# Last stage of an attention, experts and gated-MLP kernel: spatial tail stacked on 128 rows, the output rows' tails of two batches in one product, another order on entry, and unread products

**Profile.** How to read it: one execution, slowest core, us unless ns; L and a number is a source line. 1 busy time by engine, 2 the same in 40 slices (tenths; PEclk the granted TensorE clock), 3 DMA queues, 4 the chain that set the end, 5 groups by cost and what they waited for, 6 DMA issues and landing times. The chain is left out here.

```text
span 949.9 us, 17152 instructions
## 1 busy us (share of the span) xinstructions
PE 903.1 (95%) x5916; PEld 696.8 (73%) x5916; DVE 696.5 (73%) x1384; ACT 568.0 (60%) x902; POOL 183.3 (19%) x189
## 2 busy tenths in 40 slices
PE   5999999999999985999999999999879999999998
PEld 2666666666666664888888888888659889788796
DVE  5988789878978837999999999999437544445443
ACT  3766666666666643999899899899425122131130
POOL 2311113211211103122221212222105022040100
PEclk9999999999999986999999999999969999999999
DMA  4322322322321445125543455301060020110101
GB/s 120 89 70 57 90 67 59 107 70 57 107 63 52 129 162 211 34 59 194 188 177 125 140 208 215 120 32 41 0 220 1 23 77 1 63 38 7 44 1 51
DMA packets 42808, 84.72 MB, mean 89 GB/s; under 512 B 7212, under 2 KB 15660, under 8 KB 42480
## 3 DMA queue, kind: packets, MB, share of 16 engines
q1 hardware_dynamic: 37504, 71.98, 23.8%
q0 software_dynamic: 4080, 9.71, 3.0%
q10 hardware_dynamic: 1152, 2.10, 0.7%
HBM read 71.44 MB, written 15.99 MB: 92 GB/s over the span
## 5 line engine op out<-in xcount | busy, mean ns | idle before, releaser
L434 ACT COPY probs_t<-banks 128x512 f32<-128x512 f32 (+1 forms) x192 | 104.5, 559 | 80.8 <-PE banks L538 63.5
L676 DVE TENSOR_REDUCE max_tau<-banks 128x1 f32<-128x576 f32 x144 | 107.9, 749 | 36.0 <-PE banks L480 28.8
L1256 DVE TENSOR_TENSOR up_low<-w,up_high 128x1024 fp32r<-128x1024 f32 x100 | 119.0, 1223 | 10.3 <-ACT up_high L1161 7.8
L1260 DVE TENSOR_TENSOR down_low<-w,down_high 128x1024 fp32r<-128x1024 f32 x100 | 117.8, 1219 | 8.3 <-ACT down_high L1183 7.9
L388 ACT ACTIVATE w<-banks,max_tau 128x576 f32<-128x576 f32 x144 | 107.3, 745 | 24.7 <-DVE max_tau L676 23.7
L1183 ACT CAST down_high<-w 128x1024 fp32r x100 | 105.1, 1053 | 23.1 <-PE banks L1319 23.1
L1161 ACT CAST up_high<-w 128x1024 fp32r (+1 forms) x100 | 104.0, 1052 | 12.3 <-PE banks L1319 11.6
L569 PE MATMUL banks<-probs_t,v_pair 128*64 128x144 f32 x1280 | 91.9, 291 | 0.7 <-ACT probs_t L434 0.7
L1317 PE MATMUL banks<-down_high,hidden_t_high 128*128 128x512 f32 x200 | 83.3, 416 | 1.3 <-ACT y_slot L1195 1.3
L1317 PE MATMUL banks<-up_high,x_slot_t_high 128*128 128x512 f32 x200 | 81.6, 408 | 2.5 <-DVE x_slot_t_low L1264 2.5
L569 PEld LDWEIGHTS banks<-probs_t,v_pair 128*64 128x64 f32 x1280 | 75.6, 137 | 11.0 <-issue 9.7
(11 more groups left out here) (231 smaller groups left out, 1982.9 us busy)
## 6 DMA issues: line engine op xcount, KB each, us to landing
w<-in_w SPq DMA_DIRECT2D x16, 2048.0 KB, 9.0
w<-in_q SPq DMA_DIRECT2D x32, 288.0 KB, 4.2
v_pair<-in_v SPq DMA_DIRECT2D x16, 256.0 KB, 2.7
x_rows_dram<-w SPq DMA_DIRECT2D x4, 1024.0 KB, 4.5
out<-y SPq DMA_DIRECT2D x8, 512.0 KB, 2.8
w<-in_k SPq DMA_DIRECT2D x8, 432.0 KB, 5.7
k_buf<-in_k SPq DMA_DIRECT2D x8, 432.0 KB, 4.9
y<-y_rows_dram SPq DMA_DIRECT2D x3, 1024.0 KB, 5.6
```

The costliest lines, as they stand in the source:

```text
L434: nc.scalar.copy(out, src).then_inc(evacuated, 1)
L676: nc.vector.tensor_reduce(max_tau[:, n % 4, 0:1], scores(n), AX_XY, ALU.max, negate=True).then_inc(maxed, 1)
L1256: nc.vector.tensor_tensor(up_parts[1][j][:], raw_up(e, j), up_parts[0][j][:].bitcast(F32), ALU.subtract).then_inc(up_low, 1)
L1260: nc.vector.tensor_tensor(down_parts[1][j][:], raw_down(e, j), down_parts[0][j][:].bitcast(F32), ALU.subtract).then_inc(down_low, 1)
```

**Timings so far.**

| | us |
|---|---|
| median of 3 runs | 949.86 |
| the profiled execution's own time | 951.61 |
| span of its profile | 949.9 |
| PE busy | 903.1 (95%) |
| DVE busy | 696.5 (73%) |
| ACT busy | 568.0 (60%) |
| POOL busy | 183.3 (19%) |

**Computes.**

```python
def _moe2_ref(x, w_in, g_ln, w_sg, b_sg, w_out):      # x: 4 x 576 x 512
    h = x @ w_in                                      # 512 x 1024
    c = np.float32(np.sqrt(2.0 / np.pi))
    h = 0.5 * h * (1.0 + np.tanh(c * (h + 0.044715 * h ** 3)))
    d_ff = h.shape[-1]
    u, v = (h[..., :d_ff // 2], h[..., d_ff // 2:])
    mu = np.mean(v, axis=-1, keepdims=True)
    var = np.mean((v - mu) ** 2, axis=-1, keepdims=True)
    v_n = (v - mu) / np.sqrt(var + 1e-06) * g_ln
    v_s = np.einsum('ts,bsd->btd', w_sg, v_n) + b_sg[None, :, None]
    gated = u * v_s
    return (x + gated @ w_out).astype(np.float32)
```

**Patch.**

- The tail of `y` is written twice, side by side, into the transposed `y`, so `v` of the tail has its 64 rows twice on 128 partitions. The high part of the first 64 and the low part of the other 64 make one operand of 128 rows; the tail's rows of `w_sg` are stored twice too. Two matmuls of 128 rows then stand for the tail's three of 64.
- An odd batch writes the gated tail behind that of the even batch before it (columns 512 to 639), and one output row group of 128 serves both. An even batch has four row groups, an odd one five. The tails' `y` has a tile of its own, scaled by GpSimd, loaded and stored as two pieces of 64 rows.
- On entry every tile has a bank of its own, VectorE scales two tiles ahead, and the first `v` groups stand between the transposes, with the products of the high part first.
- 14 matmuls whose results nobody reads stand behind the experts' last product, and 14 more ahead of the first transpose of the last stage.

The core of the diff:

```diff
--- before.py
+++ after.py
@@ experts, behind the last slot @@
         down(SLOTS - 1, 1)
+        for _ in range(UNREAD):
+
+            nc.tensor.matmul(banks[:, 7, :], hidden_t[0][:, 0, :], down_parts[0][0][:, 0, :], start=True, stop=True)
+
+
+UNREAD = 14
@@ gmlp @@
-    y_t = [sb(f"y_t_{part}", [P, DC, S], F32R) for part in ("high", "low")]
+    y_t = [sb(f"y_t_{part}", [P, DC, S + TAIL], F32R) for part in ("high", "low")]
     v = sb("v", [P, QT, G])
-    v_parts = [sb(f"v_{part}", [P, QT, G], F32R) for part in ("high", "low")]
+    v_parts = [sb("v_high", [P, QT, G], F32R), sb("v_low", [P, FULL, G], F32R)]
+    y_tails = sb("y_tails", [P, D])
+    prob_tails = sb("prob_tails", [P, B // 2])
-    gated_parts = [sb(f"gated_{part}", [P, DC, S], F32R) for part in ("high", "low")]
+    gated_parts = [sb(f"gated_{part}", [P, DC, S + TAIL], F32R) for part in ("high", "low")]
-    def y_bank(t):
-
+    def y_bank(b, t):
+
+        if b == 0:
+            return banks[:, 2 + t, :]
         return ps_a[:, t % 2, :] if t % 4 < 2 else ps_v[:, t % 2, :]
+
+    def y_part(part, t):
+
+        if t < FULL:
+            return y_t[part][:, :, P * t:P * t + P]
+        return y_t[part][:, :, FULL * P:S + TAIL].rearrange("p c (n q) -> p c n q", n=2)
+
+    def turned_y(b, t):
+
+        r = rows(t)
+        cols = y_bank(b, t)[:, 0:DC * r].rearrange("p (c q) -> p c q", q=r)
+        return cols if t < FULL else cols.unsqueeze(2).to_broadcast([P, DC, 2, TAIL])
+
+    def row_no(b, t):
+
+        return (2 * FULL + 1) * (b // 2) + FULL * (b % 2) + t
+
+    def rows_of(b):
+
+        return FULL + b % 2
+
+    def gated_pieces(b, cols):
+
+        if b % 2 == 0 or cols.stop < S:
+            return [(cols, cols)]
+        return [(slice(cols.start, FULL * P), slice(cols.start, FULL * P)), (slice(FULL * P, S), slice(S, S + TAIL))]
@@ SyncE @@
+        def load_tails(pair):
+            for n in range(2):
+                own = slice(TAIL * n, TAIL * n + TAIL)
+                sp.dma_start(y_tails[own, :], batch_rows(io["y_rows"], 2 * pair + n, FULL * P, TAIL)).then_inc(tails_loaded, 16)
+
         load(1)
+        for n in range(2):
+            for pair in range(B // 2):
+                at = QT * (2 * pair + n) + FULL
+                sp.dma_start(prob_tails[TAIL * n:TAIL * n + TAIL, pair:pair + 1], prob[0:TAIL, at:at + 1]).then_inc(probs_loaded, 16)
+        load_tails(0)
...
+            if par == 1:
+                sp.wait_ge(row_out, row_no(b, QT))
+                for n in range(2):
+                    sp.dma_start(batch_rows(io["out"], b - 1 + n, FULL * P, TAIL), y_tails[TAIL * n:TAIL * n + TAIL, :]).then_inc(tails_stored, 16)
...
@@ GpSimd @@
+            if b % 2 == 0:
+                pool.wait_ge(tails_loaded, 16 * (b + 2))
+                pool.wait_ge(probs_loaded, 16 * B)
+                nc.gpsimd.tensor_scalar(y_tails[:], y_tails[:], prob_tails[:, b // 2:b // 2 + 1], None, ALU.mult).then_inc(tails_scaled, 1)
@@ ScalarE @@
-            nc.scalar.copy(y_t[0][:, :, P * t:P * t + r], y_bank(t)[:, 0:DC * r].rearrange("p (c q) -> p c q", q=r)).then_inc(y_high_done, 1)
+            nc.scalar.copy(y_part(0, t), turned_y(b, t)).then_inc(y_high_done, 1)
...
-                nc.scalar.copy(gated_parts[0][:, c, cols], u_t[:, c, cols]).then_inc(gated_high_done, 1)
+                for own, out in gated_pieces(b, cols):
+                    last = nc.scalar.copy(gated_parts[0][:, c, out], u_t[:, c, own])
+                last.then_inc(gated_high_done, 1)
@@ VectorE @@
-            nc.vector.tensor_tensor(v_parts[1][0:r, t, :], v[0:r, t, :], v_parts[0][0:r, t, :].bitcast(F32), ALU.subtract).then_inc(v_split, 1)
+            if t < FULL:
+                low, part = v_parts[1][:, t, :], slice(0, P)
+            else:
+
+                low, part = v_parts[0][TAIL:P, t, :], slice(TAIL, P)
+            nc.vector.tensor_tensor(low, v[part, t, :], v_parts[0][part, t, :].bitcast(F32), ALU.subtract).then_inc(v_split, 1)
...
-            nc.vector.tensor_tensor(gated_parts[1][:, c, cols], u_t[:, c, cols], gated_parts[0][:, c, cols].bitcast(F32),
-                                    ALU.subtract).then_inc(gated_split, 1)
+            for own, out in gated_pieces(b, cols):
+                last = nc.vector.tensor_tensor(gated_parts[1][:, c, out], u_t[:, c, own], gated_parts[0][:, c, out].bitcast(F32), ALU.subtract)
+            last.then_inc(gated_split, 1)
-        for t in range(QT):
-            r = rows(t)
-            dve.wait_ge(first_loaded[t], 16)
-            nc.vector.tensor_scalar(y[0][0:r, t, :], y[0][0:r, t, :], prob[0:r, t:t + 1], None, ALU.mult).then_inc(y_scaled, 1)
-            if t > 0:
-                y_low(0, t - 1)
-        y_low(0, QT - 1)
+            n = row_no(b, t)
+            dve.wait_ge(row_done, n + 1)
+            if t == FULL:
+                dve.wait_ge(tails_scaled, b // 2 + 1)
+            kept = y[b % 2][:, t, :] if t < FULL else y_tails[:]
+            nc.vector.tensor_tensor(kept, ps_r[:, n % 2, :], kept, ALU.add).then_inc(row_out, 1)
+
+        for t in range(QT + 2):
+            if t < QT:
+                r = rows(t)
+                dve.wait_ge(first_loaded[t], 16)
+                nc.vector.tensor_scalar(y[0][0:r, t, :], y[0][0:r, t, :], prob[0:r, t:t + 1], None, ALU.mult).then_inc(y_scaled, 1)
+            if t >= 2:
+                y_low(0, t - 2)
...
@@ TensorE @@
-            elif t == 4:
+            elif b > 0:
                 pe.wait_ge(y_split, QT * b + 1)
             pe.wait_ge(y_scaled, QT * b + t + 1)
             for c in range(DC):
-                last = nc.tensor.transpose(y_bank(t)[:, c * r:c * r + r], y[b % 2][0:r, t, P * c:P * c + P], ident[0:r, 0:r])
+                last = nc.tensor.transpose(y_bank(b, t)[:, c * r:c * r + r], y[b % 2][0:r, t, P * c:P * c + P], ident[0:r, 0:r])
         def row(b, t):
-            r = rows(t)
-            pe.wait_ge(gated_split, V_ITEMS * b + halves_for(t))
-            if QT * b + t >= 2:
-                pe.wait_ge(row_out, QT * b + t - (1 if t >= 2 else 0) if t >= 2 else QT * b)
+
+            n = row_no(b, t)
+            pe.wait_ge(gated_split, V_ITEMS * b + (halves_for(t) if t < FULL else V_ITEMS))
+            if n >= 2:
+                pe.wait_ge(row_out, n - 1)
             for c in range(DC):
-                last = product(ps_r[0:r, t % 2, :], lambda p: gated_parts[p][:, c, P * t:P * t + r],
+                last = product(ps_r[:, n % 2, :], lambda p: gated_parts[p][:, c, P * t:P * t + P],
                                lambda p: w_out[p][:, c, :], c == 0, c == DC - 1)
             last.then_inc(row_done, 1)
 
-        for t in range(QT):
-            turn_y(0, t)
+        def rows_of_v(b, t):
+
+            at = A_ITEMS * b
+            out = ps_a[:, (t + 1) % 2, 0:G]
+            if t >= 2:
+                pe.wait_ge(a_out, at + t - 1)
+
+            def part(a, w, first, last):
+                return nc.tensor.matmul(out, y_t[a][:, c, P * t:P * t + P], w_in[w][:, c, G:2 * G], start=first, stop=last)
+
+            pe.wait_ge(y_high_done, QT * b + t + 1)
+            for c in range(DC):
+                part(0, 0, c == 0, False)
+                part(0, 1, False, False)
+            pe.wait_ge(y_split, QT * b + t + 1)
+            for c in range(DC):
+                last = part(1, 0, False, c == DC - 1)
+            last.then_inc(a_done, 1)
+
+        for _ in range(UNREAD):
+
+            nc.tensor.matmul(banks[:, 7, :], w_in[0][:, 0, 0:P], w_in[0][:, 1, 0:512], start=True, stop=True)
+        turn_y(0, 0)
+        turn_y(0, 1)
         for b in range(B):
             at = A_ITEMS * b
             for t in range(QT):
-                r = rows(t)
-
-                pe.wait_ge(y_split, QT * b + (2 if t == 0 else QT))
-                if t >= 2:
-                    pe.wait_ge(a_out, at + t - 1)
-                for c in range(DC):
-                    last = product(ps_a[0:r, (t + 1) % 2, 0:G], lambda p: y_t[p][:, c, P * t:P * t + r],
-                                   lambda p: w_in[p][:, c, G:2 * G], c == 0, c == DC - 1)
-                last.then_inc(a_done, 1)
+                if b > 0 and t == 0:
+                    pe.wait_ge(y_split, QT * b + 2)
+                if b > 0 and t == 1:
+                    pe.wait_ge(y_split, QT * b + QT)
+                rows_of_v(b, t)
+                if b == 0:
+                    for n in ((2, 3), (4,), (), (), ())[t]:
+                        turn_y(0, n)
+            if b == 0:
+                pe.wait_ge(y_split, QT)
             for c in range(DC):
                 for half in range(2):
                     n = QT + 2 * c + half
@@ -1693,13 +1776,17 @@
 
                     pe.wait_ge(biased, V_ITEMS * b + i - 1)
                 for t in range(QT):
-                    r = rows(t)
                     if i == 0:
                         pe.wait_ge(v_split, QT * b + t + 1)
                     if b == 0 and i == 0:
                         pe.wait_ge(w_split, t + 1)
```

(57 more changed lines are left out.)

10 lines of the change are left out of this document (4 added, 6 removed).

**Outcome.** Run time went down by 2.9%.

The changed kernel takes 922.17 us (median of 4 runs, 919.19 to 925.79) against 949.99 us of the kernel before on the same chip: a ratio of 0.9705, 95% interval [0.9663, 0.9747]. The profiled execution took 924.04 us with a span of 922.3 us. PE is busy for 882.9 us (96%), DVE for 694.9 us (75%), ACT for 570.0 us (62%), POOL for 186.5 us (20%).

What follows compares the result with a forecast made beforehand. TensorE was taken as the bound of the last stage, waiting only on entry. Savings of 16.4 + 5.6 + 4.6 - 0.8 = 25.8 us gave 949.9 - 25.8 = 924.1 us, range 920.5 to 929.0.

Steps and rivals of the forecast that it cites:

- The spatial tail: Spatial product of the last stage: 14 equal products take 1.87 us an item instead of 2.38, saving 16.4 us over 32 items.
- The forecast's own product: Spatial product: 0.51 us saved an item x 32 items, given as 16.4 us.
- VectorE would keep up: Spatial items: VectorE idles 1.13 us of each, so should manage 1.87 us; split pieces in odd batches add perhaps 0.15 us.
- The forecast's strongest way to a slower kernel: Last stage: VectorE limits items to 2.5 us, low-clock unread products delay entry 6 us, about 954 us; chance of slower 0.01.
- The output rows' tails: Output rows: twelve products of a 64-column tail take 2.80 us; two of four tails go, saving 5.6 us.
- The entry: Start of the last stage: earlier first product near 695.3 us and clock kept up, less transposes and activation wait, save 4.6 us.
- a separate credit of 2 us: Entry of the last stage: unread products keep the clock up, about 2 us, counted within the 4.6 us saved.
- The unread products' own cost: Behind the experts: 14 x 0.23 = 3.3 us of unread products may reach 0.3 us past the next stage's possible start.
- The second store: End of the kernel: a second tail store costs about 0.5 us.

**Why the prediction was right.**

The forecast was 924.1 us (range 920.5 to 929.0), a gain of 25.8 us from a span of 949.9 us; measured were 922.17 us and a span of 922.3 us. The main cause is the spatial product: with the tail on 128 rows an item takes 1.85 us instead of 2.38 us, and putting the 64 rows back cost 16.7 us over 32 items. TensorE was the bound in the whole stage, so all that it no longer did came off the end: behind the entry the waits view of the changed kernel shows no wait of TensorE at all, and the two parts put back one by one, the 64 rows and twelve row products, cost within 0.3 us what they had been forecast to save.

- **The spatial tail, forecast at 16.4 us.** Measured 16.7 us. (The forecast's own product, 32 x 0.51 us, is 16.3 us; a slip of no weight.) It was read from two gaps of 0.22 to 0.24 us around the three products of 64 rows. Most of the gain is in these gaps and not in the product saved: a third tail product on 128 rows cost only 4.2 us, which leaves 12.5 us for 64 changes between 128 and 64 rows, 0.2 us each. The Trainium skill, TensorEngine Tiling (Array Packing), Key Properties, says "Mode switching requires drain"; by that rule the trace agrees, though it shows the gaps and not the drain: the product behind each change starts 0.22 or 0.23 us after the one before instead of 0.13 us, and the one behind it 0.24 or 0.23 us later.
- **VectorE would keep up.** It did, by its waits: 1.13 us of waiting for TensorE in each item became 0.59 us, 0.55 us behind work in two pieces. The forecast's strongest way to a slower kernel, items of 2.5 us set by VectorE, did not come near: VectorE has 0.55 us or more left in an item of 1.85 us.
- **The output rows' tails, forecast at 5.6 us.** Twelve products put back into each of batches 0 and 2 cost 5.6 us. The twelve of a tail took 2.80 us before, 0.23 us each as in a group of 128 columns, and no wait stood hidden behind it.
- **The entry, forecast at 4.6 us.** Measured 5.35 us, in a way that was half understood. The transposes between the products cost 1.3 us and the third group waited 1.2 us for an activation queued behind another copy, both as forecast. The excess is the first product: it came 4.8 us after the first load of `y` instead of 5.8 us. But the clock was booked as a separate credit of 2 us, as if it came by the unread products alone. Without the unread products the entry grew by 4.2 us, of which 2.8 us can be read as slower transposes and products and 1.4 us as a later landing of the second tile of `y`. With the unread products kept and the old order put back it grew by 4.9 us. The order alone gives 1.0 us, the unread products alone 0.3 us, both 5.2 us, each against a second trace of the kernel before (26.53 us). As a difference of the two kernels the forecast's sum is sound: ten products ran at the lower clock before and none after, and with the measured start of the first product (4.8 us after the first load instead of 10.8 us) its terms give 6.0 - 1.3 - 1.2 + 2.0 = 5.5 us. What it did not see is that the 2 us hang on the new order, and most of what the new order gives on the unread products.
- **Why they only pay together.** In the old order the transposes wait for VectorE between each other, and with the unread products ahead of them TensorE is busy 0.72, 0.88 and 1.11 us of three stretches of 2 us, and the granted clock falls from 1.00 to 0.50 (2.4 to 1.2 GHz) 1 us ahead of the first product. Without the unread products it is at 0.50 before the first transpose. Either way the first products meet the lower clock. In the new order, products fill the time between transposes, but without the unread ones they start at the lower clock: twelve take 5.07 us instead of 2.78 us. The Trainium skill, TensorE: Matmul & The Clock Gate, What's actually happening, says that the clock depends on how busy TensorE has been recently; the traces agree, and show besides that a stretch with sparse transposes loses the clock too, not idleness alone (whether for the gaps or for the transposes themselves is open).
- **The unread products' own cost, forecast at 0.3 us.** Measured none: from the last experts product to the first load of `y` are 4.31 us without them and 4.32 us with them. Both groups together gave the shortest entry: with only those at entry it is 2.5 us longer, these run at 0.41 us each and hold the first transpose back by 2.7 us; with only those behind the experts it is 2.25 us longer, and the clock is down when the first products come. Those behind the experts bring something that the forecast did not know of: in all eight traces with them the second tile of `y` lands early (scaled 3.7 to 4.0 us after the first load), in four of the six without them late (5.3 to 5.75 us), and in these six a packet of the instruction queue falls into the loads. That it is the cause was not tested.
- **The second store, forecast at 0.5 us.** From the start of the last product to the end there are 4.6 us, after 4.0 us: 0.6 us. In three other traces with the same two stores it was 5.1 to 5.4 us, as they took longer to issue.

In sum 16.7 + 5.6 + 5.35 - 0.6 is about 27.0 us, and the stage from the first load of `y` to the end went from 260.36 to 233.42 us, 26.9 us. The other 0.67 us of the difference of the spans lie in unchanged code and vary from run to run.

**What to carry to other kernels.**

When a tail of 64 rows stands between full tiles of 128, look at the starts of the matmuls around it: here each change of rows cost 0.2 us, the changes together three times as much as the product saved (12.5 against 4.2 us), and both went by stacking the two parts of the tail on 128 rows. Where TensorE is busy without a gap in the chain of waits, the distances between its starts add up to the right forecast. Where a stage starts with TensorE waiting for data, its clock and its order must be judged together: filler work ahead of the wait brought 0.3 us here where the first real work came in drops, and 4.2 us where it came dense, 1.4 us of them by an earlier landing.

**What the runs showed of the hardware.**

- Filler in front of sparse work did not hold the clock: with 14 unread products right up to the first transpose, the granted clock was still at 1.00 until 693 us and 0.72 and 0.50 in the next two stretches of 2 us. TensorE was busy 36%, 44% and 56% of the three stretches up to 695 us, with little but transposes.
- The clock fell in a pause of 4 us: products that took 0.23 us before it took 0.41 us behind it. The moment differs between traces: with no products at all from 685 us on, the granted clock of 687 to 689 us was 0.50 in the trace without unread products and still 1.00 in the second trace of the kernel before.
- The time up to the last stage varies by itself: over the traces with the changed code the last experts product started between 680.80 and 685.74 us. The granted clock around 350 to 360 us, where attention gives way to the experts, was 0.73 in the trace of the changed kernel that was early (682.20 us) and 0.50 in the one that was late (684.56 us). That the clock causes the difference was not tested.
- The five first loads of `y` took 2.30 or 2.31 us to issue in twelve executions and 3.44 and 3.76 us in two, and the two last stores 1.13 us in most and 1.60 to 1.87 us in three. The cause stays open.
- The fetch of instructions moved with the code: without the 14 products behind the experts, a packet of 16 KB of the instruction queue started 1.05 to 2.8 us behind the first load of `y`; with them, 7 us ahead of it.
